# Slopes moved ahead on VectorE, six G splits moved to GpSimd, and the middle row's first half stored apart

### What is the reference?

```python
# x: (2, 3008, 256); two MoE-like layers of width 2048 over 6016 tokens
X = np.fft.fft(x, axis=1); X = np.fft.fft(X, axis=2)
x = X.real.reshape(6016, 256)
h = x @ w_in1                                  # (6016, 2048)
g = np.maximum(h, 0) + alpha * np.minimum(h, 0)
x = g @ w_out1                                 # (6016, 256)
h = x @ w_in2
out = (h / (1 + np.exp(-h))) @ w_out2
```

### What was edited?

On DVE `slopes()` (five operations on 128x16) now comes before the splits of `uv`, and DVE splits only piece 0 of G. POOL splits pieces 1, 2 and 3: piece 1 ahead of the slots, the others in four parts in slots 0, 2, 4 and 6 of chunk 0. ACT makes `turn_data(0, 0)` ahead of `G_evacuate(1)`, `turn_data(0, 1)` ahead of `G_evacuate(2)`, and `G_evacuate(3)` after `turn_data(1, 0)`. The first half of `mid_even` is made after step 4 of the middle row's products instead of after the last, and SP stores and loads each half on its own.

```diff
--- before.py
+++ after.py
@@ -361,15 +361,14 @@
                              ).then_inc(mid_rows_in, 16)
 
             def spread_mid_even():
-                sp.wait_ge(mid_even_done, 2)
-                for v in range(2):
+                for v, to in enumerate((mid[:, AT_0:AT_0 + W], mid[:, AT_2:NB])):
+                    sp.wait_ge(mid_even_done, v + 1)
                     sp.dma_start(mid_even_dram[v:v + 1].rearrange("o (j p) -> p j o", p=P),
                                  mid_even[:, v, :].rearrange("p (j o) -> p j o", o=1), allow_slow_non_contiguous=True
                                  ).then_inc(mid_even_stored, 16)
-                sp.wait_ge(mid_even_stored, 32)
-                sp.wait_ge(a_copied, 2 * FT)
-                sp.dma_start(mid[:, AT_0:AT_0 + W], mid_even_dram[0:1, 0:W].broadcast_to([P, W])).then_inc(mid_even_in, 16)
-                sp.dma_start(mid[:, AT_2:NB], mid_even_dram[1:2, 0:NB - W].broadcast_to([P, NB - W])).then_inc(mid_even_in, 16)
+                    sp.wait_ge(mid_even_stored, 16 * (v + 1))
+                    sp.wait_ge(a_copied, 2 * FT)
+                    sp.dma_start(to, mid_even_dram[v:v + 1, 0:to.shape[-1]].broadcast_to([P, to.shape[-1]])).then_inc(mid_even_in, 16)
 
             def store_y(kind, c):
                 for s in range(2) if kind == 1 else (1, 0):
@@ -539,10 +538,10 @@
                 else:
                     pe.wait_ge(g_done, halves(was[0], was[1], 1))
                 fs = slice(f * P, (f + 1) * P)
-                if c == 0 and f in (0, 4):
-                    pe.wait_ge(G_lo_dve, f // 2 + 2)
-                if c == 0 and f in (8, 12):
-                    pe.wait_ge(G_lo_pool, f // 2 - 2)
+                if c == 0 and f == 0:
+                    pe.wait_ge(G_lo_dve, 2)
+                if c == 0 and f in (4, 8, 12):
+                    pe.wait_ge(G_lo_pool, f // 2)
                 for q in range(2):
                     if f == 0:
                         pe.wait_ge(uv_lo_done, 2 * c + (q + 1))
@@ -896,14 +895,14 @@
             act.wait_ge(signs_done, 2)
             nc.scalar.activation(cos_part[:, 0:1], not_mid[:, :], ACT.Copy)
             G_evacuate(0)
-            G_evacuate(1)
             act.wait_ge(turn_in, 16)
             turn_data(0, 0)
+            G_evacuate(1)
+            turn_data(0, 1)
             G_evacuate(2)
-            turn_data(0, 1)
-            G_evacuate(3)
             G_split_hi(0)
             turn_data(1, 0)
+            G_evacuate(3)
             G_split_hi(1)
             turn_data(1, 1)
             G_split_hi(2)
@@ -1147,11 +1146,10 @@
             fold(2)
             G_split_lo(0)
             rot_v(2)
-            G_split_lo(1)
+            slopes()
             split_uv_lo(0, 0)
             split_uv_lo(0, 1)
             odd_copy(0, 0)
-            slopes()
             dve.wait_ge(g_mid_made, 1)
             nc.vector.tensor_copy(g_mid[:, :], PS[:, 0, 0:FT]).then_inc(g_mid_out, 1)
             for c in range(CH):
@@ -1230,10 +1228,10 @@
             def split_wo1_lo(q):
                 pool.wait_ge(wo1_hi_done, q + 1)
 
-                if q in (0, 2):
-                    pool.wait_ge(G_lo_dve, q + 2)
-                elif q in (4, 6):
-                    pool.wait_ge(G_lo_pool, q - 2)
+                if q == 0:
+                    pool.wait_ge(G_lo_dve, 2)
+                elif q in (2, 4, 6):
+                    pool.wait_ge(G_lo_pool, q)
                 elif q == 1:
                     pool.wait_ge(G_rows_in, 16 * (F // PIECE))
                 qs = slice(q * PIECE, (q + 1) * PIECE)
@@ -1268,12 +1266,12 @@
                 nc.gpsimd.tensor_tensor(wo2_lo[:, qs], stage[:, n % 4, :], wo2_hi[:, qs].bitcast(F32), ALU.subtract
                                         ).then_inc(wo2_lo_done, 1)
 
-            def G_split_lo(n):
-                for r in range(2):
-                    pool.wait_ge(G_hi_done, 2 * n + r + 1)
-                    ns = slice(n * PIECE, (n + 1) * PIECE)
-                    nc.gpsimd.tensor_tensor(G_lo[:, r, ns], w_raw[:, n, r, :], G_hi[:, r, ns].bitcast(F32),
-                                            ALU.subtract).then_inc(G_lo_pool, 1)
+
+            def G_split_lo(n, r):
+                pool.wait_ge(G_hi_done, 2 * n + r + 1)
+                ns = slice(n * PIECE, (n + 1) * PIECE)
+                nc.gpsimd.tensor_tensor(G_lo[:, r, ns], w_raw[:, n, r, :], G_hi[:, r, ns].bitcast(F32),
+                                        ALU.subtract).then_inc(G_lo_pool, 1)
 
             def split_x3_lo(c, n):
                 hi, lo, raw, _ = x3_of(c)
@@ -1305,9 +1303,13 @@
                 nc.gpsimd.tensor_tensor(mid_prod[0:k, step % 2, :], trig_sb[0:k, j, table, :], mid_rows[0:k, v, 0:NP], ALU.mult
                                         ).then_inc(mid_prod_done, 1)
 
+
+            def mid_first():
+                pool.wait_ge(mid_sum_done, 1 + ST)
+                nc.gpsimd.tensor_tensor(mid_even[:, 0, :], mid_sum[:, 0, :], mid_fix_sb[:, 0, :], ALU.mult).then_inc(mid_even_done, 1)
+
             def mid_finish():
                 pool.wait_ge(mid_sum_done, 1 + len(MID_STEPS))
-                nc.gpsimd.tensor_tensor(mid_even[:, 0, :], mid_sum[:, 0, :], mid_fix_sb[:, 0, :], ALU.mult).then_inc(mid_even_done, 1)
                 nc.gpsimd.tensor_tensor(mid_diff[:, :], mid_sum[:, 1, :], mid_sum[:, 2, :], ALU.subtract).then_inc(mid_diff_done, 1)
                 pool.wait_ge(mid_diff_done, 1)
                 nc.gpsimd.tensor_tensor(mid_even[:, 1, :], mid_diff[:, :], mid_fix_sb[:, 1, :], ALU.mult).then_inc(mid_even_done, 1)
@@ -1319,6 +1321,8 @@
                 pair, step = wi2_at(c, f)
                 if q is not None:
                     split_wo1_lo(q)
+                elif c == 0 and f in (0, 2, 4, 6):
+                    G_split_lo(2 + f // 4, f // 2 % 2)
                 elif pair is not None:
                     split_wi2_lo(pair, step)
                 elif c in (0, 1) and (c, f) >= (0, 12) or c == 2 and f < 2:
@@ -1327,6 +1331,8 @@
                         mid_data()
                 elif mid_at(c, f) is not None:
                     mid_product(mid_at(c, f))
+                    if mid_at(c, f) == ST + 1:
+                        mid_first()
                 elif mid_at(c, f - 1) == len(MID_STEPS) - 1:
                     mid_finish()
                 elif c == NC - 1 and 7 <= f < 7 + NX:
@@ -1334,9 +1340,9 @@
 
 
             pool.wait_ge(uv_lo_done, 2)
-            G_split_lo(2)
+            G_split_lo(1, 0)
+            G_split_lo(1, 1)
             split_wo1_lo(0)
-            G_split_lo(3)
             for c in range(NC):
                 for f in range(FT):
                     i = f % 2
```

### What does the profiler show before the change?

One profiled execution on the slowest core, in us unless ns is written; L12 is line 12 of the kernel. 1 busy time (PEld: TensorE's weight loads), 2 busy tenths in 40 slices (PEclk: granted clock), 3 DMA queues, 4 the chain that ended last, 5 costly groups with the idle time before them and its releaser, 6 DMA issues.

```text
span 947.3 us, 11637 instructions
## 1 busy us (share of the span) xinstructions
PE 938.8 (99%) x4034; PEld 760.0 (80%) x4034; DVE 558.9 (59%) x861; ACT 582.4 (61%) x1001; POOL 631.2 (67%) x567
## 2 busy tenths in 40 slices
PE   9999999999999999999999999999999999999998
PEld 3588888888688888888888888888888888888886
DVE  5999899887498898897433343343343334433322
ACT  4576667766376676676666556556556555555554
POOL 0388899878198898688578557546655755665543
PEclk9999999999999999999999999999999999999999
DMA  9321100100310100200300200110020011001001
GB/s 345 122 62 45 44 1 1 45 25 1 89 45 23 55 22 12 99 1 1 121 11 1 88 1 1 44 44 1 1 88 1 0 44 45 1 1 44 0 1 44
DMA packets 22805, 38.34 MB, mean 40 GB/s; under 512 B 4296, under 2 KB 18008, under 8 KB 21978
## 3 DMA queue, kind: packets, MB, share of 16 engines
q1 hardware_dynamic: 22746, 37.60, 11.3%
HBM read 25.23 MB, written 12.35 MB: 40 GB/s over the span
## 4 chain that ended last, share of the span: by engine, by line
PE 95%; DVE 3%; DMA 1%; issue 0%; ACT 0%; SPq 0%; DVEq 0%; ACTq 0%
PE PS L519 31%; PE PS L520 31%; PE PS L521 31%; PE PS L500 2%; PE PS L474 1%; DMA w_raw<-w_in_dram 1%; DVE eo L947 0%; DVE eo L954 0%; DVE G_lo L1000 0%; DVE eo L962 0%; DVE h L1107 0%; DVE slope L1037 0%; DVE ab L963 0%; DVE folded L965 0%; SPq L337 0%
## 5 line engine op out<-in xcount | busy, mean ns | idle before, releaser
L1355 POOL TENSOR_TENSOR g_lo<-h,g_hi 128x502 fp32r<-128x502 f32 x192 | 246.5, 1285 | 197.3 <-ACT g_hi L889 193.6
L519 PE MATMUL PS<-g_lo,wo_hi 128*128 128x502 f32 x768 | 300.1, 391 | 1.0 <-DVE uv L1018 0.6
L1345 POOL TENSOR_TENSOR g_lo<-h,g_hi 128x502 fp32r<-128x502 f32 x192 | 250.7, 1327 | 74.7 <-ACT g_hi L856 73.8
L520 PE MATMUL PS<-g_hi,wo_lo 128*128 128x502 f32 x768 | 299.6, 390 | 0.0
L521 PE MATMUL PS<-g_hi,wo_hi 128*128 128x502 f32 x768 | 298.2, 388 | 0.0
L851 ACT ACTIVATE PS<-h,slope 128x502 f32<-128x502 f32 x192 | 123.5, 675 | 79.6 <-DVE h L1102 79.6
L519 PEld LDWEIGHTS PS<-g_lo,wo_hi 128*128 128x128 f32 x768 | 144.8, 189 | 32.2 <-issue 1.0
L521 PEld LDWEIGHTS PS<-g_hi,wo_hi 128*128 128x128 f32 x768 | 145.0, 189 | 30.7
L520 PEld LDWEIGHTS PS<-g_hi,wo_lo 128*128 128x128 f32 x768 | 144.6, 188 | 29.4
L875 ACT ACTIVATE h<-h 128x502 f32<-128x502 f32 x144 | 89.2, 620 | 107.9 <-DVE h L1134 103.9
L889 ACT ACTIVATE g_hi<-h 128x502 fp32r<-128x502 f32 x192 | 119.9, 625 | 53.9 <-PE PS L521 44.5
(11 more groups left out here) (133 smaller groups left out, 1147.9 us busy)
## 6 DMA issues: line engine op xcount, KB each, us to landing
xin<-xfold_dram SPq DMA_DIRECT2D x6, 1032.0 KB, 7.0
x_scratch<-y SPq DMA_DIRECT2D x12, 502.0 KB, 2.7
out_dram<-y SPq DMA_DIRECT2D x12, 502.0 KB, 3.4
stage<-w_out_dram SPq DMA_DIRECT2D x16, 256.0 KB, 2.7
trig_sb<-trig_dram SPq DMA_DIRECT2D x3, 754.0 KB, 13.3
w_raw<-w_in_dram SPq DMA_DIRECT2D x8, 256.0 KB, 6.6
x_even_raw<-x_scratch SPq DMA_DIRECT2D x3, 502.0 KB, 3.5
x_even_raw<-x_scratch SPq DMA_DIRECT2D x6, 251.0 KB, 3.8
```

The source lines that it names most:

```text
L519: nc.tensor.matmul(dst, a_hi, b_lo, start=first, stop=False, skip_group_check=more)
L520: nc.tensor.matmul(dst, a_lo, b_hi, start=False, stop=False, skip_group_check=more)
L1345: nc.gpsimd.tensor_tensor(g_lo[:, i, s, :], h[:, i, s, :], g_hi[:, i, s, :].bitcast(F32), ALU.subtract).then_inc(lo1_done, 1)
L1355: nc.gpsimd.tensor_tensor(g_lo[:, i, s, :], h[:, i, s, :], g_hi[:, i, s, :].bitcast(F32), ALU.subtract).then_inc(lo2_done, 1)
```

### How long did it take before?

| | before |
|---|---|
| median of 3 runs | 949.87 us |
| profiled execution, its own time | 949.1 us |
| its span | 947.3 us |
| mean granted PE clock | 0.998 |
| PE busy | 938.8 us (99%), 4034 instructions |
| DVE busy | 558.9 us (59%) |
| ACT busy | 582.4 us (61%) |
| POOL busy | 631.2 us (67%) |
| PE's share of the chain that ended last | 95% |

### What happened to the run time?

The kernel needs nearly the same time, 0.47% more.

| | before | after |
|---|---|---|
| median | 949.58 us (5 runs) | 953.96 us (5 runs, 953.33 to 954.92) |
| ratio, 95% interval | | 1.0047 [1.0036, 1.0058] |
| profiled execution, its own time | 949.1 us | 953.5 us |
| its span | 947.3 us | 951.7 us |
| DVE busy | 558.9 us | 564.7 us |

The change makes the kernel 0.47% slower; 946.4 us was predicted.

The account below looks back on a forecast made before the run. PE was taken to bound the kernel, so only its waits and clock could give time: 1.1 + 0.6 + 1.7 - 0.2 + 0.3 = 3.5 us off 949.87, giving 946.4 us, range 945.0 to 948.5.

Parts of the forecast that it names:

- PE bounds, and only its waits and clock give time: PE runs without a gap from about 10 to 42.4 us and from 46 us on; only its waits and clock can give.
- Both early waits go (1.1 + 0.6 us): PE's waits for DVE's g of slot 0, 1.1 us, and for DVE's last odd copy, 0.6 us, both go.
- the low clock (1.7 us): Right behind the two waits PE was granted 0.52 of its clock for 3.5 us; probably goes, worth 1.7 us.
- a new wait of 0.2 us at slot 3: A new wait of about 0.2 us appears at slot 3, taken off the gain.
- The slopes take under 1 us together ahead of the uv splits: With POOL idle the five tiny operations take under 1 us together, hidden behind ACT's uv work; first a_sb 3 us sooner.
- Piece 1 of G must leave DVE for this: From 33.4 us DVE spends 1.2 us on G's second piece, which the change gives to POOL.
- The middle row gives about 0.3 us: At chunk 3 DVE waited 1.87 us for the middle row; PE felt some 0.3 us of it, counted as gain.
- POOL's splits fit: 3.9 us a slot against PE's 4.2: First eight slots: POOL's 1.29 us split plus two g_lo, 3.9 us, against PE's 18 matmuls, 4.2 us.
- a tiny DVE operation at 38.6 us: The slopes' operation starting at 38.62 ends as POOL's split does, at 39.7; such operations take up to 1.12 us beside POOL.
- The way to slower that it named: If waits for ACT of 1 us come on top in seven slots, PE loses about 5 us: 952 us; slower, chance 0.04.

### Why the prediction failed

**The main cause.** With piece 1 of G's low parts moved to GpSimd (POOL) and pieces 2 and 3 moved into its slots 0 to 6, two VectorE (DVE) operations that read two tensors from SBUF were kept out until a row of POOL instructions was over. One split of uv took 5.46 us instead of 0.67, one operation of the second fold 5.08 instead of 0.68. TensorE (PE) waited 2.5 and 0.3 us for the first and 3.4 us for the second, behind which its clock was granted at 0.56 to 0.58 for about 4 us. Letting POOL wait for DVE at those two places, with all its work kept, took the kernel from 953.96 to 945.61 us. Making only the first gap gave 950.0 us, with the second collision still there. Putting only the G splits back gave 945.32 us, without either collision. Moving only the G splits in the kernel before gave 954.08 us, with the first collision (5.40 us) and not the second. So the moved splits are needed for both collisions, and enough for the first alone.

**How the splits lead to the collisions.** At the first place a G split fills the 0.83 us that POOL idled there before. At the second it is indirect: the last G split ended at 73.55 us, 34 us earlier, and POOL idled 1.3 us twice in between. The kernels differ in whether DVE waits for PE at the first slot of chunk 1. It did for 0.50 us before the change and with the G splits put back, and POOL had a gap of 0.34 us behind it. In the changed kernel, and with only the first gap made (where DVE was 1.25 us later against PE than with the splits put back), it did not wait, and POOL had no gap. So the second collision may well be a consequence of the first; that is argued and not shown.

**PE bounds, and only its waits and clock give time.** Right. Outside those two places PE is full from 41 us on, and of DVE's two losses, 4.8 and 4.4 us, 2.8 and 3.4 us became waits of PE.

**Both early waits go (1.1 + 0.6 us), and with them the low clock (1.7 us); a new wait of 0.2 us at slot 3.** Right but for the last, which did not come: from 41 to 60 us PE was busy throughout. Without the collisions chunk 0 took 63.9 to 64.1 us against 67.56, 3.4 to 3.7 us less, where the sum had 3.2. The clock's share was the weaker part: with the G splits alone PE had the early waits again, and its clock stayed at 1.00 from 41 to 50 us.

**The slopes take under 1 us together ahead of the uv splits.** Right: about 0.75 us, each 0.17, since POOL is idle there. Before, they took 3.1 us, the longest of them 1.19 us and not the 1.12 that the prediction read.

**Piece 1 of G must leave DVE for this.** It was counted as 1.2 us of the chain taken away. Put back behind the slopes it cost nothing: DVE had to wait for ACT there anyway.

**The middle row gives about 0.3 us.** Right in size: PE's idle 0.37 us behind it is gone and DVE's wait fell from 1.9 to 0.4 us. The stretch from chunk 1's output to the end became 0.56 us shorter, of which 0.32 also came with the G splits alone, so about 0.24 us is left for the middle row.

**POOL's splits fit: 3.9 us a slot against PE's 4.2.** This is the step that failed. The budget held for POOL itself, 3.75 us a slot, but it was compared with PE's pace only. From 50 us on the first slots run at DVE's pace, 3.56 us a slot (DVE's a_sb starts at 46.02, 49.57, 53.13 and 56.68), so POOL falls behind and does not idle until 65.16. Its fit says nothing on who else needs the gaps. The prediction had seen that a tiny DVE operation at 38.6 us lasted until POOL's ended, used it for the slopes, and did not ask it of the uv and fold operations in the same engine's later slots. The way to slower that it named, seven waits for ACT on POOL of 1 us each, was put at 952 us (by its own terms 946.4 + 7 x 0.7 = 951.3). That lies near the measured time by luck. In the first eight slots POOL waited for ACT in slots 0, 1 and 6 alone: PE was full through the first two waits (1.3 and 2.1 us), and the third (4.2 us) came from the held-up DVE, for which ACT waited.

The Trainium skill says in "SBUF — State Buffer", section "Who interferes with whom", that a VectorE instruction with two SBUF inputs contends with a GpSimd instruction that reads SBUF, and one with at most one SBUF input does not. The trace agrees: 5.46 us against 0.67 for the first kind, 675 and 736 ns unchanged for the second. The same page, section "SBUF: two separate sides", says that whichever of the two starts first gets the shared pair of ports for the whole instruction, and that the other fully blocks. Here DVE was kept out for four POOL instructions in a row at 60 us and six at 108 us, not for one.

**Left open.** What decides who is next when both are ready. In the changed kernel DVE was kept out at 107.95 us; with the G splits alone it got in at 112.26 us, at the same place of the program, after waiting only for the end of one POOL instruction. The traces differ in when ACT finished the g_hi that POOL's next g_lo needed. In the changed kernel:

```profile
107.48 0.63 ACT L855 ACTIVATE g_hi<-h 128x502 fp32r<-128x502 f32 x1 [0.26 <-DVE h L1106]
```

With the G splits alone:

```profile
112.02 0.63 ACT L856 ACTIVATE g_hi<-h 128x502 fp32r<-128x502 f32 x1 [0.50 <-PE PS L521]
```

It was done 0.62 us before g_lo started at 108.73, and 0.11 us before g_lo started at 112.76. The other places fit: at 60.24 us, where DVE was kept out, the g_hi for POOL's next operation was done 0.95 us before that started; with one or two gaps made, DVE got in between two POOL operations at 65.44 and 66.88 us, where it was done 0.20 and 0.17 us before. So POOL working without a gap was not enough to keep DVE out; its next operation also had its data well ahead. No run varied this by itself.

### What carries over to other kernels?

Before giving POOL more work, list the DVE operations that read two tensors from SBUF, and look whether POOL still has a gap near each; a fitting total is not enough. Where it has none, a semaphore wait on POOL for that one DVE operation gives the turn over at a cost to POOL of 0.6 us, and here the two were worth 4.0 and 4.4 us of the kernel's median. Look at the places that come later too: here the second collision came 34 us after the last moved split. And short setup operations belong where POOL is still idle: the same five took 0.75 us there and 3.1 us beside it.

### What did the runs show of the hardware?

- POOL working back to back can hold a DVE operation with two SBUF tensors for several POOL instructions: 5.46, 5.40, 5.08 and 5.04 us for operations of about 0.7 us. Elsewhere in these kernels such an operation waited only for the POOL instruction under way (0.93 and 1.11 us). The DVE operations of h, with a tensor in PSUM, kept their 675 and 736 ns.
- After waits of 3.37 and 3.35 us PE was granted 0.56 to 0.58 for 4 us and 0.50 for about 5.5 us (its level of 1.2 GHz instead of 2.4 most or all of the time). After the wait of 2.49 us of the changed kernel it kept 1.00; with the G splits alone it fell to 0.53 after one of 2.4 us. Before the change it fell after waits of 1.14 and 0.62 us; with the G splits alone there were waits of 1.02 and 0.60 us at the same place, and it did not fall. So the price of a wait in clock, 0, about 1.7 or about 2.8 us here, could not be read from its length.
